# Nine of 32 weight half-units combined beside attention instead of four, the other 23 packed into chunk 3

**Profiler page.** How to read it: one execution, slowest core, us unless ns; L and a number is a source line. 1 busy time by engine, 2 the same in 40 slices (tenths; PEclk the granted TensorE clock), 3 DMA queues, 4 the chain that set the end, 5 groups by cost and what they waited for, 6 DMA issues and landing times.

```text
span 887.9 us, 13928 instructions
## 1 busy us (share of the span) xinstructions
PE 872.6 (98%) x5029; PEld 789.1 (89%) x5029; DVE 619.8 (70%) x951; ACT 423.0 (48%) x866; POOL 219.4 (25%) x300
## 2 busy tenths in 40 slices
PE   9999999999999999999998989999999999999998
PEld 8988788888887888888887879999999999999998
DVE  6867776867668765665555467888747898477773
ACT  6866565654545454544444444335423355233432
POOL 2856655235433220032453340000000000000000
PEclk9999999999999999999999999999999999999999
DMA  8635554354544333117999996778897777887771
GB/s 265 187 100 147 137 163 93 83 116 107 136 108 86 67 76 68 28 48 225 296 271 283 308 287 210 255 263 255 278 301 258 252 264 258 292 272 253 256 261 70
DMA packets 186323, 170.53 MB, mean 192 GB/s; under 512 B 87824, under 2 KB 148368, under 8 KB 186256
## 3 DMA queue, kind: packets, MB, share of 16 engines
q1 hardware_dynamic: 164832, 167.00, 62.2%
q10 hardware_dynamic: 21424, 2.65, 2.0%
HBM read 128.52 MB, written 34.08 MB: 183 GB/s over the span
## 4 chain that ended last, share of the span: by engine, by line
PE 86%; DVE 5%; DMA 4%; SPq 2%; issue 1%; ACT 1%; ACTq 1%; POOL 1%; DVEq 0%; POOLq 0%
PE acc L1043 9%; PE acc L1044 9%; PE acc L1045 9%; PE acc L1101 6%; PE acc L1109 5%; PE acc L1108 5%; PE hid L1008 5%; PE hid L984 5%; PE hid L1009 5%; PE att L1043 4%; PE att L1044 4%; PE att L1045 4%; PE att L923 3%; PE att L886 3%; DMA stage<-w_raw 2%; DMA combos<-stage 1%
## 5 line engine op out<-in xcount | busy, mean ns | idle before, releaser
L1101 PE MATMUL acc<-g_hi,w_out_hi 128*128 128x512 f32 x256 | 101.1, 395 | 1.5 <-DVE g_lo L1657 1.5
L1008 PE MATMUL hid<-x_hi,w_in_hi 128*128 128x512 f32 (+1 forms) x252 | 98.1, 389 | 0.5 <-DVE R L1652 0.5
L1109 PE MATMUL acc<-g_hi,w_out_lo 128*128 128x512 f32 x252 | 98.2, 390 | 0.0
L1108 PE MATMUL acc<-g_lo,w_out_hi 128*128 128x512 f32 x252 | 98.1, 389 | 0.0
L984 PE MATMUL hid<-x_lo,w_in_hi 128*128 128x512 f32 (+1 forms) x252 | 95.5, 379 | 0.0
L1009 PE MATMUL hid<-x_hi,w_in_lo 128*128 128x512 f32 (+1 forms) x252 | 95.3, 378 | 0.0
L1344 ACT ACTIVATE g<-G 128x768 fp32r<-128x768 f32 x72 | 61.0, 848 | 70.7 <-PE acc L1045 38.1
L1652 DVE SCALAR_TENSOR_TENSOR R<-R,hid 128x512 f32<-128x512 f32 (+1 forms) x63 | 40.9, 649 | 65.0 <-ACT R L1263 65.0
L1700 DVE TENSOR_TENSOR g<-G,g 128x768 fp32r<-128x768 f32 x72 | 68.1, 955 | 24.8 <-ACT g L1344 24.8
L1263 ACT ACTIVATE R<-hid 128x512 f32<-128x512 f32 (+1 forms) x63 | 36.1, 573 | 94.5 <-PE hid L984 82.2
L1043 PE MATMUL acc<-xhi,ring_hi 128*128 128x384 f32 x192 | 64.2, 335 | 0.3 <-DVE G L1709 0.3
(11 more groups left out here) (278 smaller groups left out, 2261.8 us busy)
## 6 DMA issues: line engine op xcount, KB each, us to landing
ring_hi<-combos SPq DMA_DIRECT2D x134, 512.0 KB, 4.3
ring_lo<-combos SPq DMA_DIRECT2D x34, 512.0 KB, 4.2
combos<-stage SPq DMA_DIRECT2D x56, 256.0 KB, 3.6
combos<-stage SPq DMA_DIRECT2D x56, 192.0 KB, 3.5
stage<-w_raw SPq DMA_DIRECT2D x28, 256.0 KB, 3.3
out_t<-X SPq DMA_DIRECT2D x12, 384.0 KB, 5.7
X<-w_in SPq DMA_DIRECT2D x16, 256.0 KB, 3.0
X<-w_out SPq DMA_DIRECT2D x16, 256.0 KB, 3.2
```

The source lines that it names most:

```text
L1008: nc.tensor.matmul(bank, w_hi[0][:, at], x_hi[:, k, x0:x0 + t], start=(k == 0), stop=False)
L1101: nc.tensor.matmul(bank, w_hi[1][:, at], g_hi[:, g, 0:t], start=(s == 0), stop=False)
L1108: nc.tensor.matmul(bank, w_hi[1][:, at], g_lo[:, g, 0:t], start=False, stop=False)
L1109: last = nc.tensor.matmul(bank, w_lo[1][:, at], g_hi[:, g, 0:t], start=False, stop=(s == J - 1))
```

**Starting point.**

| | before |
|---|---|
| time, median of 3 (us) | 884.31 (883.67 to 886.02) |
| profiled execution's span (us) | 887.9 |
| TensorE (PE) busy | 872.6 us, 98% |
| VectorE (DVE) busy | 619.8 us, 70% |
| ScalarE (ACT) busy | 423.0 us, 48% |
| GpSimd (POOL) busy | 219.4 us, 25% |
| DMA moved | 170.53 MB, mean 192 GB/s |

**Computes.**

```python
q_p, k_p = phi(q * scale), phi(k * scale)      # 4 batches, 8 heads, 576 tokens, 64 wide, 128 features
kv  = einsum('bhsm,bhsd->bhmd', k_p, v); z = sum(k_p, axis=2)
x   = (q_p @ kv) / (q_p . z + 1e-6)            # -> 2304 tokens x 512
h   = x @ moe_w_in;  x = (h * clip(h + 3, 0, 6) / 6) @ moe_w_out     # 512 -> 2048 -> 512
h   = x @ moe2_w_in; out = (h / (1 + exp(-1.702 * h))) @ moe2_w_out  # 512 -> 2048 -> 512
```

**Modification.** Nine half-units are made beside attention, at the ends of blocks 20, 20, 24, 24, 28, 28, 36, 40 and 44. They are loaded two halves ahead, summed on POOL one half ahead, split on ACT and DVE at the end of the block (POOL's own `early_combos` and `early_lows` go), and stored one half later. The first of each pair stands in the free last columns of X, the others in columns of X that belong to the chunk being worked on, whose `x_hi` and `x_lo` have been made; that chunk's evacuation waits for the stores. The other 23 are loaded one every 4/3 halves from half 96, the last at half 125, so that none is loaded in chunk 4.

```diff
-EARLY_PREP = 4
-LAST_PREP = 25
+EARLY_BLOCKS = (20, 20, 24, 24, 28, 28, 36, 40, 44)
+EARLY_PREP = len(EARLY_BLOCKS)
+LAST_COLUMNS, CHUNK_COLUMNS = 4, 5
...
         def prep_half(u):
 
-            v = u - EARLY_PREP
-            return 30 + 8 * u if v < 0 else 6 * J + v * 3 // 2 if u < LAST_PREP else 8 * J + 3 * (u - LAST_PREP)
-
-        def preps_at(half, early, late_by):
-
-            return [u for u in range(PREPS) if half == prep_half(u) + (early if u < EARLY_PREP else late_by + 2 * (u >= LAST_PREP and late_by > 2))]
+            return 6 * J + (u - EARLY_PREP) * 4 // 3
 
         def late_preps_at(half, late_by):
 
-            return [u for u in preps_at(half, late_by, late_by) if u >= EARLY_PREP]
+            return [u for u in range(EARLY_PREP, PREPS) if half == prep_half(u) + late_by]
+
+        def early_preps_at(half, after_block):
+
+            return [u for u, n in enumerate(EARLY_BLOCKS) if half == 2 * n + after_block]
...
             if u < EARLY_PREP:
-                raw, sums, high, sums_high = (x_at(k, TOKENS - S, 512) for k in range(KC))
+                token = TOKENS - S if stage_of(u) == LAST_COLUMNS else STARTS[EARLY_BLOCKS[u] // J]
+                raw, sums, high, sums_high = (x_at(k, token, 512) for k in range(KC))
...
# sync: load_raw
-                if u == 0:
+                if s == LAST_COLUMNS:
                     sp.wait_ge(w_ready, ITEMS)
+                elif s == CHUNK_COLUMNS:
+                    chunk = EARLY_BLOCKS[u] // J
+                    sp.wait_ge(x_hi_ready, x_highs_to(chunk, KC - 1))
+                    sp.wait_ge(x_ready, x_highs_to(chunk, KC - 1))
...
-                for u in preps_at(g, 4, 5):
+                for u in early_preps_at(g, 1) + late_preps_at(g, 5):
                     store_combos(u)
-                for u in preps_at(g, 0, 0):
+                for u in early_preps_at(g, -2) + late_preps_at(g, 0):
                     load_raw(u)
...
# gpsimd
-                for u in preps_at(g, 2, 2):
+                for u in early_preps_at(g, -1) + late_preps_at(g, 2):
                     prepare(u)
-                    if u < EARLY_PREP:
-                        early_combos(u)
-                        early_lows(u)
...
# scalar: evacuate(c), the same in vector's
+                if uses_before((c + 1) * J, CHUNK_COLUMNS) > 0:
+                    act.wait_ge(stored_prep[CHUNK_COLUMNS], 64 * uses_before((c + 1) * J, CHUNK_COLUMNS))
...
# scalar: end of block n
+                for u in early_preps_at(2 * n, 0):
+                    high_plain(u)
+                    high_sums(u)
...
# vector: end of block n, after evacuate
+                for u in early_preps_at(2 * n, 0):
+                    low_plain(u)
+                    low_sums(u)
```

More of the change, by code:

```diff
@@ L173, in build @@
         load_w = [sem(f"load_w{i}") for i in range(W_SLOTS)]
-        load_prep = [sem(f"load_prep{i}") for i in range(5)]
-        stored_prep = [sem(f"stored_prep{i}") for i in range(5)]
+        load_prep = [sem(f"load_prep{i}") for i in range(6)]
+        stored_prep = [sem(f"stored_prep{i}") for i in range(6)]
         prep_added = sem("prep_added")
@@ L439, in prep_half, with uses_before, uses_in_all @@
         def prep_half(u):
-            v = u - EARLY_PREP
-            return 30 + 8 * u if v < 0 else 6 * J + v * 3 // 2 if u < LAST_PREP else 8 * J + 3 * (u - LAST_PREP)
-        def preps_at(half, early, late_by):
-            return [u for u in range(PREPS) if half == prep_half(u) + (early if u < EARLY_PREP else late_by + 2 * (u >= LAST_PREP and late_by > 2))]
+            return 6 * J + (u - EARLY_PREP) * 4 // 3
         def late_preps_at(half, late_by):
-            return [u for u in preps_at(half, late_by, late_by) if u >= EARLY_PREP]
+            return [u for u in range(EARLY_PREP, PREPS) if half == prep_half(u) + late_by]
+        def early_preps_at(half, after_block):
+            return [u for u, n in enumerate(EARLY_BLOCKS) if half == 2 * n + after_block]
         def stage_of(u):
-            return (u - EARLY_PREP) % 4 if u >= EARLY_PREP else 4
+            if u >= EARLY_PREP:
+                return (u - EARLY_PREP) % 4
+            return LAST_COLUMNS if EARLY_BLOCKS[u] in EARLY_BLOCKS[u + 1:] else CHUNK_COLUMNS
         def uses_of(u):
-            return u + 1 if u < EARLY_PREP else (u - EARLY_PREP) // 4 + 1
+            return sum(1 for v in range(u + 1) if stage_of(v) == stage_of(u))
+        def uses_before(n, place):
+            return sum(1 for v in range(EARLY_PREP) if stage_of(v) == place and EARLY_BLOCKS[v] < n)
+        def uses_in_all(place):
+            return sum(1 for v in range(PREPS) if stage_of(v) == place)
         def stage(u):
             if u < EARLY_PREP:
-                raw, sums, high, sums_high = (x_at(k, TOKENS - S, 512) for k in range(KC))
+                token = TOKENS - S if stage_of(u) == LAST_COLUMNS else STARTS[EARLY_BLOCKS[u] // J]
+                raw, sums, high, sums_high = (x_at(k, token, 512) for k in range(KC))
             else:
@@ L796, in prepare @@
                 nc.gpsimd.tensor_tensor(s4, second, s2, ALU.subtract).then_inc(prep_added, 1)
[L798 to L809, removed]
             def x_first_sums():
@@ L1227, in quotient_part @@
                 if a == PAIRS - PPB and half == 0 and h == 0:
-                    act.wait_ge(stored_prep[4], 64 * EARLY_PREP)
+                    act.wait_ge(stored_prep[LAST_COLUMNS], 64 * uses_in_all(LAST_COLUMNS))
                 nc.scalar.activation(x_at(k, token, HALF, h * D, (h + 1) * D), bank[h * D:(h + 1) * D, 0:HALF], ACT.Copy)
@@ L1274, in evacuate @@
                     act.wait_ge(acc_done, (c + 1) * (KC - 1))
-                    act.wait_ge(stored_prep[3], 64 * uses_of(PREPS - 1))
+                    act.wait_ge(stored_prep[3], 64 * uses_in_all(3))
                     nc.scalar.activation(rows_1[:, 0:WIDE], acc[0][:], ACT.Copy, scale=1.0 / 6.0).then_inc(evac_act, 2)
                     return
+                if uses_before((c + 1) * J, CHUNK_COLUMNS) > 0:
+                    act.wait_ge(stored_prep[CHUNK_COLUMNS], 64 * uses_before((c + 1) * J, CHUNK_COLUMNS))
                 for m in range(0, KC, 2):
@@ L1335, in g2_high_part @@
                     if c == 0:
-                        for u in range(PREPS - 3, PREPS):
-                            act.wait_ge(stored_prep[stage_of(u)], 64 * uses_of(u))
+                        for place in range(3):
+                            act.wait_ge(stored_prep[place], 64 * uses_in_all(place))
                 elif name == "31":
@@ L1662, in evacuate @@
                     dve.wait_ge(out_done, (c + 1) * J)
-                    dve.wait_ge(stored_prep[3], 64 * uses_of(PREPS - 1))
+                    dve.wait_ge(stored_prep[3], 64 * uses_in_all(3))
                     nc.vector.tensor_scalar(rows_1[:, WIDE:2 * WIDE], acc[1][:], 1.0 / 6.0, None, ALU.mult).then_inc(evac_dve, 2)
                     return
+                if uses_before((c + 1) * J, CHUNK_COLUMNS) > 0:
+                    dve.wait_ge(stored_prep[CHUNK_COLUMNS], 64 * uses_before((c + 1) * J, CHUNK_COLUMNS))
                 for m in range(1, KC, 2):
```

**Effect.** Change in run time: +7.9%.

| | before | after |
|---|---|---|
| time, median (us) | 885.04 (883.67 to 886.02, 4 runs) | 954.5 (953.8 to 958.6, 4 runs) |
| ratio after/before, 95% interval | | 1.0795 (1.0771 to 1.0819) |
| profiled execution's span (us) | 887.9 | 952.8 |
| PE busy / PE not busy (us) | 872.6 / 15.3 | 892.0 / 60.8 |
| DVE busy (us) | 619.8 | 612.0 |

The account below looks back on a forecast made before the run. PE was taken to bound the kernel, so only its waits and clock could move the time. Terms -5.9 + 0.7 + 1.2 = -4.0 us gave 880.3 us, range 875.0 to 885.5.

Parts of the forecast that it names:

- Five more half-units beside attention are off PE's path, 0.7 us of waits: Attention part: five added half-units cost DVE 6.2 us, off PE's path; only 0.7 us of new PE waits.
- In chunk 3 the DMA at 295 GB/s is the limit, slack takes most, 1.2 us of waits: Chunk 3: denser pace needs 310 GB/s; 23 half-units run some 4 us late, slack absorbs most, PE waits 1.2 us.
- The strongest counter-case: Chunk 3: stages reused after 5.33 halves, not 6; gates held back, evacuation wait about 8 us, total about 888 us.
- Chunk 4 without loads gives back 5.9 us: Around chunk 4: 5.9 of 8.9 us lost removed, all 4.2 us of g_lo waits, evacuation wait and clock partly.
- the wait for the evacuation itself: Around chunk 4: PE's 3.0 us wait for chunk 3's evacuation, with 1.7 us of clock loss, should go only in part.

**Why the prediction was wrong.**

The forecast was 880.3 us, a gain of 4 us; the kernel took 954.5 us, 8% more than before. The main cause of the loss is the order of SyncE's program, which issues nearly all transfers of this kernel one after another and stops at each wait. Beside attention the weight loads stood behind another wait and ten transfers, as before the change, but ACT and DVE now needed their data, in front of work for PE, where only POOL had needed it; in chunk 3 each load came directly behind the stores of its own buffer. With the loads moved in these two places and nothing else altered the kernel took 885.24 us instead of 954.5.

- **"Five more half-units beside attention are off PE's path, 0.7 us of waits": failed, it was 34.5 us.** I had priced DVE's busy time as five more half-units, 6.2 us where it was busy 72 of 100 us. It was nine, since the four that POOL had made alone came to DVE too: 11.2 us (5.0 + 6.2, with both places mended). Even so DVE had room for it: with the early loads moved ahead of the block moves in SyncE's program and all the work left in place, attention ended at 384.5 us, against 385.0 before the change and 419.5 after it, and the one wait left for the state was 0.9 us. What I had not priced is when the data come. The load, "two halves ahead" by its index, stood behind a wait for DVE and ten block moves of 6.8 us, where the early loads had stood before the change too; the low parts were now made on DVE, in order in front of the attention state, instead of wholly on POOL, where a late load had hurt nobody. PE waited six times, 25.6 us in all (2.6 to 6.0 us each), and the granted clock was lower after each: 0.50 to 0.72 over the next 3 to 6 us.

- **"In chunk 3 the DMA at 295 GB/s is the limit, slack takes most, 1.2 us of waits": failed, it was 35.9 us, and by another mechanism.** The DMA moved less than before, 204 GB/s against 269 to 286, and it could have moved more: with each late load one half later in SyncE's program, at the same pace, it moved 316 GB/s and chunk 3 took 99.8 us instead of 133.4 (97.5 before the change). The limit was that a load reusing a stage came directly behind that stage's stores, so SyncE waited 55.7 us in 19 waits for stores it had just issued, and one half-unit took 5.7 us where 3.7 were scheduled. The index arithmetic shows it: at one unit per 3/2 halves the reload of a stage lies six halves after the load, and the stores of the next unit can stand in front of it, as they do for every other load; at 4/3 it lies five or six, and in neither case do another unit's stores stand between a stage's stores (five halves after the load) and its reload.

- **The strongest counter-case had the right suspect and the wrong size.** It named the stage reuse after 5.33 halves and gave 888 us. It spoke of the length of the round trip; the runs showed that reuse after 5.33 halves costs chunk 3 at most 2.3 us (99.8 against 97.5), and that the place in the queue cost the rest. I gave the counter-case a wait at the evacuation of 8 us, and that was 8.6, but left out that each of 18 rounds takes 2 us longer than scheduled, and the attention part altogether.

- **"Chunk 4 without loads gives back 5.9 us": right in size for the part behind the evacuation, not as a sum.** From the evacuation of chunk 3 to the end the changed kernel took 399.9 us against 405.3, a gain of 5.4 us, and with the late pace of before it vanished (405.7 us). An empty chunk 4 does matter: the four versions of the changed kernel with no load in it took 399.8 to 400.8 us there, the two with one load 405.2 and 405.7 us. Against the kernel before the size is less sure, since its one profiled execution was some 4 us longer than a typical one, and where is not known. But the wait for the evacuation itself, which I let shrink, grew from 3.0 to 8.6 us, and was still 4.7 us with both places mended, with the clock at 0.50 instead of 0.67 in the 5 us behind it. That kernel, with the early loads ahead of the block moves and the late ones half later, took 885.24 us against 886.15 (ratio 0.9987, 0.9974 to 1.0000): the aim of the change is worth about 1 us, between nothing and 2.3.

**What to carry to other kernels.**

When a transfer starts is set by its place in the issuing engine's program, behind every wait that stands before it, and not by the index at which it is written; when work is moved or its pace is changed, list what that queue has in front of it at each new place. A load that reuses a buffer should not stand directly behind the stores that free it: put another unit's stores between, even if the load is then written later. When work moves from an engine that nobody waits for to one whose program also feeds the critical engine, its data must be there on time, however much idle time that engine has.

**What the runs showed of the hardware that was not expected.**

- The DMA was not full where its busy share in the profile was 0.97 at 286 GB/s (455 to 480 us before the change): with a better order the same kind of traffic ran at 316 GB/s over 64 us, and at 330 GB/s over 25 us in the kernel with both places mended, where the share reads 1.05 and 1.09. So a share near 1 is no proof of a ceiling. The Trainium skill, page "DMA: Bandwidth & Descriptors", section "Specifications", lists about 358 GB/s as the limit of HBM for one core, half of a stack's 716. The figures above lie below it, but stretches of 5 us lie just above it: 360 GB/s before the change (520 to 525 us), and 366 GB/s (495 to 500 us) in the kernel with the early loads ahead of the moves and the late ones at the pace of before. On one core, this case shows no ceiling at 358.
- A wait of PE can cost more than its length: all waits and pauses together came to 45.5 us more than before, and the matmuls, the same 5029, were busy 19.4 us longer, some 0.4 us for each us of idling. It depends on the wait. In chunk 3 of the changed kernel, after waits of 1.5 and 1.2 us (ending at 464 and 471 us) the granted clock was still 1.00 over the next 4 us; after waits of 3.9 and 4.5 us (ending at 481 and 499 us) it was 0.50.
